# Reordering the first two chunks: VectorE work between the levels, column means, logit weights and the low parts of W_out

### Which function is being tuned?

```python
for t in range(S):                                   # B, H, S, D = 4, 8, 768, 48
    cur = einsum('bhd,bhe->bhde', u[None] * kt, vt)
    y[:, :, t] = einsum('bhd,bhde->bhe', rt, state + cur)
    state = wt[:, :, :, None] * state + einsum('bhd,bhe->bhde', kt, vt)
h = x @ w_in                                         # 3072 x 384 @ 384 x 1024
e = exp(h - max(h)); solu = h * (e / (sum(e) + 1e-09))
x2 = ((solu - mean(solu)) / sqrt(var(solu) + 1e-06) * g_ln) @ w_out
expert = argmax(x2 @ w_gate); gate = softmax(x2 @ w_gate)[expert]
out = gate * (relu(x2 @ w1[expert]) @ w2[expert])    # 8 experts, all in float32
...
```

### Which lines change?

In chunk 0 the operations of VectorE that belong to no level are spread one between two levels, or put behind the last; the column means run behind level 5, with short warm-ups in their place. In round 1 the low parts of W_out and the products and bonus of chunk 2 move behind later levels, and the logit weights are made in the order 1, 2, 0, one before `up(t0, 0)`, two behind `up(t0, 1)`; the transposed weights of k = 0 are kept in the XO buffers, so that no copy waits for another's reader. In round 2 `product_k(3)` stands behind `state_scale`. The diagonal is now merged behind all six levels instead of five.

```diff
-        WCT = [HE, EX, HE]
+        WCT = [[XO[p][:, :, :].rearrange("p i n -> p (i n)")[:, 0:4 * P] for p in range(2)],
+               [EX[:, 4 * P * p:4 * P * (p + 1)] for p in range(2)], [HE[:, 4 * P * p:4 * P * (p + 1)] for p in range(2)]]
+        LW_ORDER = (1, 2, 0)
...
             def diagonal_merged():
-                dve.wait_ge(s["lev_copied"], LV - 1)
+                dve.wait_ge(s["lev_copied"], LV)
...
             def scores(g, l):
-                elif l == LV - 1 and g == 0:
-                    dve.wait_ge(s["diag_merged"], 1)
...
             def solu(m):
-                if m:
+                if m == 0:
+                    dve.wait_ge(s["wl_done"], 2)
+                else:
...
             VectorE, round g
-                if 1 <= g < NG - 1:
+                if 3 <= g < NG - 1:
                     product_k(g + 1)
...
                     state_scale(g - 1)
-                if 1 <= g < NG - 1:
+                if g == 2:
+                    product_k(3)
+                if 2 <= g < NG - 1:
                     product_u(g + 1)
...
                     pyramid(g, 1)
                 if g == 0:
                     product_k(0)
-                    product_u(0)
...
-                if g == 1:
-                    bonus(2)
-                    wout_low(0)
                 if now:
                     decay(g, 2)
                     scores(g, 2)
                     pyramid(g, 2)
                 if g == 0:
-                    bonus(0)
-                    win_low(0)
-                    win_low(1)
-                if here:
-                    if g == 1:
-                        wout_low(1)
+                    product_u(0)
+                if here:
                     hmax(t0)
                     if g == 1:
                         x_low(t1)
                         solu(t0)
-                        logits_low()
...
                     pyramid(g, 3)
                 if g == 0:
-                    win_low(2)
-                    win_low(3)
+                    bonus(0)
+                if g == 1:
+                    wout_low(0)
...
                     pyramid(g, 4)
                 if g == 0:
-                    product_k(1)
-                    diagonal_merged()
+                    win_low(0)
+                if g == 1:
+                    wout_low(1)
+                    logits_low()
                 if here:
                     ln_low(t0, 0)
                     hmax(t1)
...
                     pyramid(g, 5)
+                if g == 1:
+                    product_k(2)
                 if here:
                     solu(t1)
+                if g == 1:
+                    product_u(2)
+                    bonus(2)
...
                 if g == 0:
+                    for i in range(1, 4):
+                        win_low(i)
+                    diagonal_merged()
+                    product_k(1)
                     product_u(1)
                     bonus(1)
                     centre()
...
             ScalarE
             def wct_copy(k):
-                if k == 0:
+                if k == 2:
                     act.wait_ge(s["consts_f"], 1)
-                if k == 2:
-                    act.wait_ge(s["wl_done"], 1)
-                nc.scalar.copy(WCT[k][:, :], PH[:, :]).then_inc(s["wct_copied"], 1)
+                for p in range(2):
+                    last = nc.scalar.copy(WCT[k][p], PH[:, 4 * P * p:4 * P * (p + 1)])
+                last.then_inc(s["wct_copied"], 1)
...
                         wout_high()
-                        logits_high()
                         x_high(t1)
...
                     square(t0)
+                if g == 1:
+                    logits_high()
...
             TensorE, round g
                 if g == 1:
-                    logit_weights(0)
                     wc_transposed(2)
                     logit_weights(1)
...
                     levels(g, 2)
                 if g == 0:
                     warm(PH[:, 512:1024], 9)
+                if here:
+                    x_transposed(t1)
+                    up(t0, 1)
                 if g == 1:
                     logit_weights(2)
-                if here:
-                    x_transposed(t1)
-                    up(t0, 1)
...
                 if g == 1:
-                    warm(YP[1], 11)
+                    logit_weights(0)
+                    warm(YP[1], 3)
...
                     levels(g, 4)
                 if g == 0:
-                    column_means(0)
+                    warm(PH[:, 512:1024], 4)
...
                     levels(g, 5)
                 if g == 0:
-                    for part in range(1, 4):
+                    warm(PH[:, 512:1024], 4)
+                    for part in range(4):
                         column_means(part)
```

More of the change, by code:

```diff
@@ L886, in exp @@
                 act.wait_ge(s["hmax_ready"], m + 1)
+                if m == 0:
+                    act.wait_ge(s["wl_done"], 1)
                 if m:
@@ L1208, in logit_weights @@
                 pe.wait_ge(s["wct_copied"], k + 1)
-                if k == 0:
+                if k == LW_ORDER[0]:
                     pe.wait_ge(s["wg_in"], 16)
@@ L1212, in logit_weights @@
                 for j in range(KF):
-                    last = nc.tensor.matmul(PM[1][:, j * E:(j + 1) * E], WCT[k][:, j * P:(j + 1) * P], WG[:, k, :],
-                                            start=(k == 0 and j == 0), stop=(k == KD - 1), skip_group_check=True)
+                    last = nc.tensor.matmul(PM[1][:, j * E:(j + 1) * E], WCT[k][j // 4][:, j % 4 * P:(j % 4 + 1) * P], WG[:, k, :],
+                                            start=(k == LW_ORDER[0] and j == 0), stop=(k == LW_ORDER[-1]),
+                                            skip_group_check=True)
                 last.then_inc(s["wl_done"], 1)
@@ L1257, in _ @@
                     warm(PH[:, 512:1024], 9)
-                if g == 1:
-                    logit_weights(2)
                 if here:
@@ L1262, in _ @@
                     up(t0, 1)
+                if g == 1:
+                    logit_weights(2)
                 if last_one:
```

### Where does the old version spend its time?

How to read it: one execution, slowest core, us unless ns; L and a number is a source line. 1 busy time by engine, 2 the same in 40 slices (tenths; PEclk the granted TensorE clock), 3 DMA queues, 4 the chain that set the end, 5 groups by cost and what they waited for, 6 DMA issues and landing times.

```text
span 781.0 us, 25279 instructions
## 1 busy us (share of the span) xinstructions
PE 732.8 (94%) x10148; PEld 637.5 (82%) x10149; DVE 467.2 (60%) x866; ACT 302.4 (39%) x575; POOL 300.0 (38%) x369
## 2 busy tenths in 40 slices
PE   7899999999999999999998769999999999999993
PEld 4587898888888888888887627999999999999993
DVE  5877888888889888887874660564346264400000
ACT  4242343333333334333444304444444444444441
POOL 3400122213222142521404123666566556655552
PEclk9799999999999999999999989999999999999998
DMA  9430314223153331522003353344345333111100
GB/s 332 166 144 2 107 61 144 72 95 124 57 191 95 112 125 53 182 78 101 24 2 113 102 175 130 122 122 156 92 140 161 117 121 118 38 47 42 37 20 10
DMA packets 30905, 80.64 MB, mean 103 GB/s; under 512 B 3738, under 2 KB 14277, under 8 KB 29280
## 3 DMA queue, kind: packets, MB, share of 16 engines
q1 hardware_dynamic: 24608, 62.55, 23.7%
q0 software_dynamic: 5632, 15.99, 6.3%
q10 hardware_dynamic: 576, 0.79, 0.3%
HBM read 68.08 MB, written 12.62 MB: 103 GB/s over the span
## 4 chain that ended last, share of the span: by engine, by line
PE 53%; issue 19%; POOL 16%; DVE 3%; ACT 2%; POOLq 2%; DMA 1%; SPq 1%; ACTq 0%; DVEq 0%
PE PM L1169 14%; PE PH L1136 13%; POOL LNT L426 8%; PE PL L1048 8%; POOL out_rows L411 3%; PE PL L1080 3%; POOL RKW L403 2%; PE PL L1064 2%; PE PH L1324 2%; PE PL L1346 2%; PE PL L1108 2%; PE PM L1156 1%; PE PM L1122 1%; PE PL L1156 1%; PE PM L1095 1%
## 5 line engine op out<-in xcount | busy, mean ns | idle before, releaser
L1346 PE MATMUL PL<-WB,LNT 128*128 x744 | 137.2, 339 | 2.4 <-POOL LNT L426 2.4
L1324 PE MATMUL PH<-WB,XT 128*128 x558 | 138.2, 400 | 0.9 <-POOL XT L418 0.9
L1346 PEld LDWEIGHTS PL<-WB,LNT 128*128 128x128 f32 x744 | 128.1, 188 | 2.6 <-issue 2.6
L1324 PEld LDWEIGHTS PH<-WB,XT 128*128 128x128 f32 x558 | 102.6, 188 | 24.2 <-issue 1.4
L656 DVE CAST WB<-RAW 128x512 fp32r<-128x512 f32 x84 | 45.6, 557 | 123.6 <-PE PH L1324 76.7
L1136 PE MATMUL PH<-WB,XT 128*128 128x512 f32 x432 | 114.9, 411 | 1.6 <-DVE XT L575 1.2
L1169 PE MATMUL PM<-WB,LNT 128*128 128x394 f32 x576 | 113.7, 350 | 1.1 <-DVE LNT L605 1.1
L426 POOL TENSOR_TENSOR LNT<-HE,LNT 128x512 fp32r<-128x512 f32 x62 | 83.7, 1368 | 70.4 <-ACT HE L1005 70.3
L1169 PEld LDWEIGHTS PM<-WB,LNT 128*128 128x128 f32 x576 | 104.6, 191 | 3.1 <-issue 1.3
L1048 PEld LDWEIGHTS PL<-RKW 48*64 48x64 f32 x4608 | 76.5, 138 | 25.8 <-issue 18.6
L1136 PEld LDWEIGHTS PH<-WB,XT 128*128 128x128 f32 x432 | 80.2, 193 | 18.7 <-DVE XT L575 1.5
(11 more groups left out here) (160 smaller groups left out, 979.8 us busy)
## 6 DMA issues: line engine op xcount, KB each, us to landing
RAW<-in_w SPq DMA_DIRECT2D x32, 768.0 KB, 4.5
RKW<-in_rkw SPq DMA_DIRECT2D x12, 1024.0 KB, 5.3
RAW<-in_rk_rows SPq DMA_DIRECT2D x12, 768.0 KB, 5.0
RKW<-xs POOLq DMA_DIRECT2D x33, 193.0 KB, 2.7
RKW<-in_rkw SPq DMA_DIRECT2D x12, 512.0 KB, 6.2
V<-in_v SPq DMA_DIRECT2D x12, 384.0 KB, 7.1
RKW<-in_w_in SPq DMA_DIRECT2D x1, 1536.0 KB, 9.7
RAW<-in_w_out SPq DMA_DIRECT2D x1, 1536.0 KB, 15.7
```

Source lines behind the costliest of these rows:

```text
L1324: last = nc.tensor.matmul(PH[:, 512 * half:512 * half + 512], XST[x][:, k * P:(k + 1) * P], WB[:, bass.ds(off + (w * WSZ + k * F + 512 * h ...
L1346: last = nc.tensor.matmul(PL[:, F + 512 * par:F + 512 * par + DM], HRT[x][:, k * P:(k + 1) * P], WB[:, bass.ds(off + ((2 + w) * WSZ + k * ...
```

### What were the times without the change?

| what | before |
|---|---|
| time, median of 3 (us) | 784.62 (781.97 to 785.85) |
| profiled execution, its own time (us) | 782.55 |
| its span (us) | 781.0 |
| mean granted TensorE clock | 0.979 |
| TensorE matmul, busy | 732.8 us, 94% |
| VectorE, busy | 467.2 us, 60% |
| ScalarE, busy | 302.4 us, 39% |
| `decay` on VectorE, mean of 60 | 1.311 us |
| `scores` on VectorE, mean of 72 | 0.908 us |
| w_in's low parts, last two | 24.48 to 26.30 us of the span |
| load of chunk 1 issued | 26.33 us |
| `levels` of chunk 1, level 0, starts on TensorE | 37.01 us |
| `hmax`, `solu` on VectorE in round 1 | 1.23 us, 1.22 us |
| `ln_low` on VectorE in round 1 | 0.68 to 0.70 us |
| TensorE granted clock, 26 to 34 us | 0.50 |
| granted clock, 52 to 54 and 60 to 62 us | 0.50 |

### What happened to the run time?

Run time went up by 1.0%.

| | before | changed |
|---|---|---|
| median time, 17 runs each (us) | 783.15 (780.93 to 787.38) | 791.33 (786.4 to 795.2) |
| ratio, 95% interval | 1 | 1.0102 (1.0081 to 1.0122) |
| profiled execution, its own time (us) | 782.55 | 795.2 |
| its span (us) | 781.0 | 793.6 |
| mean granted clock | 0.979 | 0.971 |

The changed kernel is 1.0% slower, some 8 us. The profiled execution is the slowest of its 17, so its trace shows 12.6 us where the medians show 8.2; what follows reads places from it, and sizes from the times.

A forecast was written before the change was run, and what follows sets the result against it. The first 80 us bind, since TensorE is nearly always busy afterwards. A loss of 1.4 us from the late bonus and row load, less 1.5 us of clock, left nothing: 785.0 us, range 780.5 to 790.0.

The forecast's parts named there:

- Early gains ahead of the first `up` half: Chunks 0 and 1: idle gap of 3.09 us shrinks, chunk 1's level 0 starts about 1 us earlier, `up(0, 0)` about 3.
- strongest way to a slower outcome: Before chunk 1's load lands, TensorE idles 3 to 4 us and drops to half speed: about 790 us; slower had chance 0.20.
- The clock credit: Round 1: one `up` half like `up(0, 0)`, 3.89 us at the slow clock against 2.33, recovers 1.5 us.
- The end of bonus(2): VectorE, chunk 1's late levels: operations moved there make bonus(2) end near 79.3 us, where it ended at 50.7 before.
- What hangs on the bonus: After bonus(2): chunk 3's row load, 5.1 us, then products and decay, 3.1 us, put tile 2's x_low at 87.5 against 86.1.

### Why was the prediction wrong?

The forecast was 785.0 us, no measurable change, with 780.5 to 790.0 us as its range; the kernel took 791.33 us, 1.0% more than before. **The main cause is that the bonus of chunk 2, the small VectorE reduction that releases both GpSimd's filling of that chunk's diagonal and the load of chunk 3's rows, now ends at 86 us instead of 51 us. With it and its products put back alone the kernel took 782.45 us, ratio 1.0025 instead of 1.0102: about 6 of the 8 us.** The rest points to the late split of w_in, which delays chunk 1's load: with both put back the ratio is 0.9988, but between the bonus alone and both the intervals overlap.

- *Early gains ahead of the first `up` half* (`up(0, 0)`, the first half of the first layer for tile 0). The prediction took it that the idle gap of 3.09 us in chunk 0 would shrink, and it did, to 2.14 us. It took it that w_in's low parts, about 4 us later, would start chunk 1's level 0 only 1 us earlier, and that `up(0, 0)` would start 3 us earlier once a logit pass of 1.95 us had moved. The first number was right: 36.13 us against 37.01. The second was not: `up(0, 0)` started at 54.43 us instead of 51.54, 2.9 us later. What the sum left out the prediction had written down only as its strongest way to a slower outcome: TensorE stood idle 3.51 us for chunk 1's load, a further 2.60 us (0.91 before) for nothing that the profile shows, and the granted clock was 0.50 from 38 to 46 us. Level 1 of chunk 1 started at 48.08 us instead of 43.84. With w_in's parts back at their old places the idle wait was gone and the ratio fell by 0.27% (by 0.37% where the bonus was early too), 2 to 3 us.

- *The clock credit.* The prediction let one half of `up` win back 1.5 us by running at full clock. The first half for tile 0, which it had cited as slow, did not (3.89 us in both traces). Another did, as a trade: `up(0, 1)` took 2.34 us instead of 3.89, but the logit pass that now stands ahead of `up(1, 0)` took 3.42 us and that half 3.77 instead of 2.33, with a granted clock of 0.50 from 66 to 70 us and TensorE busy throughout. Moving the logit passes moved the slow stretch with them. In the kernel with both parts put back, both halves for tile 0 ran in 2.35 us, the half for tile 1 in 3.85: net nothing that the times resolve.

- *The end of bonus(2).* The prediction had it at 79.3 us, from the first `up` half of tile 1 at 63.4 us, 3.5 us of TensorE work and 12.4 us of VectorE operations; it was 85.99 us. The 12.4 us were right (73.64 to 85.99 us). The start was 5.4 us off, 68.80 us, and the 3.5 us of TensorE work took 4.84, part of it at the slow clock.

- *What hangs on the bonus.* This is the step that failed: it had "Only then is chunk 3's row load issued: 5.1 us to landing, then product_k(3), product_u(3) and a decay (3.1 us)", and nothing else. The bonus also lets GpSimd fill diagonal(2). That took 2.83 us and held `scores(2, 0)` for 1.87 us and, through GpSimd's written order, the scale of tile 0's result, its copy out of PSUM at 90.19 us and chunk 1's k transposes, where TensorE stood idle 2.79 us and lost its clock (0.50 from 92 to 96 us). The row load itself never held the changed kernel: VectorE reached product_k(3) without a wait for it. Bonus end to x_low of tile 2 was 9.1 us, close to the 8.2 forecast, which is luck, as it went through other instructions (the row path had about 1 us to spare at product_k(3), and 0.25 us at the decay behind it, which waited for TensorE), and the k transposes and the slow clock of this round were in no term of the sum. Putting only tile 0's scale ahead of the diagonal gave ratio 1.0088, not told apart from 1.0102, as `scores(2, 0)` still waited. Filling the hole with 14 warm-up matmuls gave 1.0056, with round 2 at 36.94 instead of 39.43 us: part of the loss is clock, the larger part of it in the trace is wait. A late row load with an early diagonal gave 1.0030, not told apart from the 1.0025 with an early load too, though its trace shows a wait of 1.72 us for it; the times leave room for about 3 us of it, so how the 6 us split between the diagonal and the row path stays open.

- *Range.* The slower outcome was priced at about 790 us and given a chance of 0.20. It rests on the early hole alone, which the runs put at 2 to 3 us and not the 5 that 790 us asks for; that 790 lies near the measured 791.33 us is luck. The larger hole, in round 2, was in no outcome, and the two came together.

The Trainium skill, "TensorE: Matmul & The Clock Gate", What's actually happening, says that "the default state is throttled, and activity releases the throttle". The traces agree for the holes: after 3.51 and 2.79 us of idle time the clock was 0.50, and with the second hole filled it stayed at 1.00. The gap of 2.14 us in chunk 0 left it at 1.00.

### What carries over to other kernels?

Before an operation is moved to a later place, list every engine that its semaphore releases, and what stands behind the released operation in that engine's written order; an operation that is short and idle-looking (0.95 us here) can hold three engines. A gap on TensorE can cost its length and then a stretch at half speed (here behind 2.79 and 3.51 us of idle time, not behind 2.14), so a rival that opens a gap belongs in the sum and not beside it. Where two branches leave the same late event, removing one shows little; undo the event.

### What did the runs show of the hardware?

TensorE's clock fell without any idle time. In the changed kernel TensorE was busy 4.00 of 4.00 us from 66 to 70 us at a granted clock of 0.50, during and behind the second of two passes of 16 matmuls of 128x8, with no idle time since 52 us; in all seven kernels with that order the `up` half behind them took 3.6 to 4.4 us instead of 2.33.

The clock is not the same from one execution to the next. The first `up` half of round 1 took 3.89 us in the changed kernel's trace and 2.35 in that of the kernel with the warm-up in the hole, which differs only in instructions that come later.

GpSimd's fill of a diagonal took 1.91 us before at 50.80 us, where VectorE was idle for most of it, and 2.83 us in the changed kernel, where it began at 86.07 us, 0.16 us behind the start of a 1.22 us decay on VectorE; the decay was not lengthened. In chunk 0 of the changed kernel it was the other way round: the fill began first, at 21.60 us, and took 1.91 us, and a decay that began 0.70 us behind it took 2.30 us. The Trainium skill, "SBUF — State Buffer", Terms, describes a port pair that VectorE and GpSimd share and that one holds for a whole instruction while the other waits; the trace fits that, as 2.83 us is near the 1.06 us that the decay still had to run plus 1.91.

The gap in the first outputs in which TensorE waited for nothing that the profile shows was 0.91 us before and 2.60 us in the changed kernel, and 0.54 to 2.35 us in the six experiments. Nothing that was run says why.
